# Places of tiles and weights in SBUF, modulo 256 bytes instead of 128

## The diff under test

`LINE` goes from 128 to 256. In the second mixture the high parts of streamed tiles stand at 64 and their low parts at 96, the high parts of weights at 0 and their low parts at 32, modulo 256. To put low weights 32 bytes further, `early`, `late` and `w2` get a padding of `APART` = 8 elements between high and low parts, and `w2` is laid out with all high slots first and all low slots behind. In the first mixture weights go to 0 and streamed tiles to 32. No instruction's operation, operands or order changes.

```diff
@@ -95,8 +95,9 @@
         base = (nc.sbuf_base + 31) // 32 * 32
         size_of = lambda shape: (int(np.prod(shape[1:])) * 4 + 31) // 32 * 32
         top = [base]
-        LINE = 128
-        MOVING1, WEIGHTS1, MOVING, WEIGHTS = 64, 32, 32, 96
+        LINE = 256
+        MOVING1, WEIGHTS1, MOVING, WEIGHTS = 32, 0, 64, 0
+        APART = 8
         behind = lambda at, by: (at - by + LINE - 1) // LINE * LINE + by
 
         def sb(name, shape, dt=f32, at=None):
@@ -125,7 +126,7 @@
         ab = sb("ab", [P, 2, CT])
         ab_hi = sb("ab_hi", [P, 2, CT], f32r)
         ab_lo = sb("ab_lo", [P, 2, CT], f32r)
-        x1_end = top[0] = max(top[0], w2_at + size_of([P, W2_RING, 2, D]))
+        x1_end = top[0] = max(top[0], w2_at + size_of([P, 2, W2_RING * D + APART]))
         const_sb = sb("const_sb", [P, P + SUB + 2])
         ident = const_sb[:, 0:P]
         ident32 = const_sb[:, P:P + SUB]
@@ -191,26 +192,26 @@
         csum, cden, cinv = (sbs(n, [P, E]) for n in ("csum", "cden", "cinv"))
         spot[0] = behind(spot[0], MOVING)
         xs_hi = sbs("xs_hi", [P, NP, TW], f32r)
-        xs_at = spot[0]
+        xs_at = spot[0] = behind(spot[0], MOVING + 4 * APART)
         xs_lo = sbs("xs_lo", [P, NP, TW], f32r)
         xs_sum = sb("xs_sum", [P, NP, TW], at=xs_at)
         xw_at = spot[0]
         xw = sbs("xw", [P, TW])
         w2_first = sb("w2_first", [P, D], at=xw_at)
         spot[0] = behind(spot[0], WEIGHTS)
-        early = sbs("early", [P, 2, EARLY, P], f32r)
+        early = sbs("early", [P, 2, EARLY * P + APART], f32r)[:, :, 0:EARLY * P].rearrange("p s (i c) -> p s i c", c=P)
         end_of(made_at)
         staged = sb("staged", [P, 2, D], at=made_at)
 
         spot = [behind(W_at, WEIGHTS)]
         first_hi = sbs("first_hi", [P, 5, P], f32r)
         end_of(W_at + 2 * size_of([P, D]))
-        spot = [W_at + 2 * size_of([P, D])]
+        spot = [spot[0]]
         first_raw = sbs("first_raw", [P, KD, P])
         spot[0] = behind(spot[0], WEIGHTS)
-        late = sbs("late", [P, 2, NP - EARLY, P], f32r)
+        late = sbs("late", [P, 2, (NP - EARLY) * P + APART], f32r)[:, :, 0:(NP - EARLY) * P].rearrange("p s (i c) -> p s i c", c=P)
         end_of(W_lo_at)
-        spot = [behind(W_lo_at, WEIGHTS)]
+        spot = [behind(W_lo_at, WEIGHTS + 4 * APART)]
         first_at = spot[0]
         first_lo = sbs("first_lo", [P, 5, P], f32r)
         first_sum = sb("first_sum", [P, 5, P], at=first_at)
@@ -220,10 +221,11 @@
         w2_raw = sbs("w2_raw", [P, 3, D])
         end_of(w2_at)
         spot = [w2_at]
-        w2 = sbs("w2", [P, W2_RING, 2, D], f32r)
+        w2 = sbs("w2", [P, 2, W2_RING * D + APART], f32r)[:, :, 0:W2_RING * D].rearrange("p s (i d) -> p i s d", d=D)
         end_of(x1_end)
         spot = [behind(wab_at, MOVING)]
         h_hi = sbs("h_hi", [P, 6, TW], f32r)
+        spot[0] = behind(spot[0], MOVING + 4 * APART)
         h_lo = sbs("h_lo", [P, 6, TW], f32r)
         tb = sbs("tb", [P, 7, TW])
         Pb = [Pb0] + [sbs(f"Pb{i}", [P, 2, TW]) for i in range(1, PB)]
```

## The program it belongs to

```python
# attention: for every step t, S = 768, 4 x 8 heads of 48
y[:, :, t] = einsum('bhd,bhde->bhe', rt, state + u * kt * vt)
state = wt * state + kt * vt
# first mixture, 3072 tokens, D = 384, F = 1024
h = (x @ w1) * (x @ w2) @ w3
x = h @ w_out
# second mixture, E = 8 experts, D = 384, F = 1024
P = exp(x @ w_gate - max), normalised by rows and columns 8 times
for e in range(E):
    out += P[:, e:e+1] * (maximum(x @ w1[e], 0) @ w2[e])
```

## Baseline

| | before |
|---|---|
| median of three runs | 2042.37 us |
| profiled execution | 2041.97 us, span 2040.2 us |
| TensorE matmuls | 2004.2 us, 98% of the span |
| TensorE weight loads | 1670.1 us, 82% |
| VectorE, ScalarE, GpSimd | 66%, 39%, 29% |
| granted TensorE clock | 0.998 |
| HBM traffic | 153 GB/s over the span |

### Profiler output for the unedited kernel

The page is one execution under the profiler, slowest core; times in us unless marked ns, Lnnn a source line. Parts: engine busy times, 40 slices in busy tenths (PEclk is TensorE's granted clock), DMA queues, the critical chain, the costliest instruction groups (busy, mean ns, idle before and its releaser), DMA issues.

```text
span 2040.2 us, 40259 instructions
## 1 busy us (share of the span) xinstructions
PE 2004.2 (98%) x16048; PEld 1670.1 (82%) x16048; DVE 1353.9 (66%) x2123; ACT 791.5 (39%) x1454; POOL 600.2 (29%) x873
## 2 busy tenths in 40 slices
PE   7899999999999999999999999999999999999999
PEld 5699999999887778787878888888877888888887
DVE  4677777773686777786686556655667565566556
ACT  4555555553434333333433333333334333333332
POOL 2376776770574776770030000000020000000000
PEclk9999999999999999999999999999999999999999
DMA  9443343331266677774434444343444344444432
GB/s 220 96 125 108 112 125 110 107 100 29 97 246 231 233 255 256 250 264 167 174 124 160 148 156 157 129 173 132 155 142 134 132 165 157 148 153 137 162 134 94
DMA packets 118521, 316.11 MB, mean 155 GB/s; under 512 B 11856, under 2 KB 45552, under 8 KB 118336
## 3 DMA queue, kind: packets, MB, share of 16 engines
q1 hardware_dynamic: 102432, 259.07, 39.4%
q0 software_dynamic: 14944, 53.68, 7.6%
q10 hardware_dynamic: 960, 0.79, 0.2%
HBM read 239.87 MB, written 71.27 MB: 153 GB/s over the span
## 4 chain that ended last, share of the span: by engine, by line
PE 92%; DVE 4%; issue 2%; ACT 1%; DMA 0%; SPq 0%; POOL 0%; DVEq 0%; ACTq 0%
PE ps L1604 23%; PE ps L1606 23%; PE ps L1605 23%; PE ps L1408 5%; PE ps L1409 4%; PE ps L1410 4%; PE ps L1481 3%; PE ps L1431 2%; PE ps L1520 1%; PE ps L1522 1%; DVE xs_lo L1106 1%; DVE tb L1294 1%; DVE tb L1331 1%; PE ps L1503 1%; PE ps L1443 0%
## 5 line engine op out<-in xcount | busy, mean ns | idle before, releaser
L1021 ACT ACTIVATE h_hi<-tb 128x512 fp32r<-128x512 f32 x378 | 239.0, 632 | 609.7 <-DVE tb L1331 570.5
L1606 PE MATMUL ps<-h_hi,w 128*128 128x512 f32 x1152 | 455.2, 395 | 0.0
L1604 PE MATMUL ps<-h_hi,w 128*128 128x512 f32 x1152 | 453.5, 394 | 0.4 <-DVE h_lo L1299 0.3
L1605 PE MATMUL ps<-h_lo,w 128*128 128x512 f32 x1152 | 451.8, 392 | 0.0
L821 ACT ACTIVATE tb<-ps 128x512 f32<-128x512 f32 x378 | 224.7, 594 | 348.6 <-PE ps L1606 343.2
L1299 DVE SCALAR_TENSOR_TENSOR h_lo<-tb,h_hi 128x512 fp32r<-128x512 f32 x382 | 272.0, 738 | 83.9 <-ACT h_hi L1021 81.0
L1294 DVE TENSOR_TENSOR tb<-ps,tb 128x512 f32<-128x512 f32 x252 | 172.8, 686 | 181.0 <-PE ps L1606 180.4
L1290 DVE TENSOR_TENSOR tb<-tb,ps 128x512 f32<-128x512 f32 x252 | 172.2, 685 | 179.2 <-PE ps L1606 178.8
L1331 DVE SCALAR_TENSOR_TENSOR tb<-tb,Pb 128x512 f32<-128x512 f32 x348 | 258.2, 742 | 25.0 <-DVE tb L1294 0.9
L1604 PEld LDWEIGHTS ps<-h_hi,w 128*128 128x128 f32 x1152 | 216.5, 188 | 51.8 <-issue 3.3
L1605 PEld LDWEIGHTS ps<-h_lo,w 128*128 128x128 f32 x1152 | 216.4, 188 | 49.9
(11 more groups left out here) (158 smaller groups left out, 3278.7 us busy)
## 6 DMA issues: line engine op xcount, KB each, us to landing
early<-w_rows SPq DMA_DIRECT2D x63, 1024.0 KB, 5.5
late<-w_rows SPq DMA_DIRECT2D x63, 896.0 KB, 5.2
w<-w_rows SPq DMA_DIRECT2D x128, 384.0 KB, 4.4
w_rows<-batch POOLq DMA_DIRECT2D x105, 384.0 KB, 3.4
w_rows<-w SPq DMA_DIRECT2D x64, 384.0 KB, 3.5
Pb<-p_rows SPq DMA_DIRECT2D x24, 512.0 KB, 6.1
w_raw<-w POOLq DMA_DIRECT2D x16, 576.0 KB, 6.2
w_raw<-w SPq DMA_DIRECT2D x16, 576.0 KB, 5.8
```

The source lines that it names most:

```text
L1021: nc.scalar.activation(h_hi[:, slot_of(G, b), :], tb[:, t_of(G, b), :], ACT.Relu).then_inc(h_hi_made, 1)
L1604: mm(o, w_hi, x_hi, start=start, stop=False, skip_group_check=True)
L1605: mm(o, w_hi, x_lo, start=False, stop=False, skip_group_check=True)
L1606: return mm(o, w_lo, x_hi, start=False, stop=stop, skip_group_check=True)
```

## Forecast, written ahead of the run

TensorE's matmul pace was taken as the bound; from 8 to 25 us for distances, at most 3 us in the first mixture and nothing for DMA, it took 15 us off: 2027 us, between 1999 and 2043.

## On the chip

About level: a run takes 0.31% more time than it did.

The changed kernel takes 2047.67 us (median of seven runs, 2045.76 to 2048.3) against 2041.44 us for the kernel before in its seven runs. The ratio is 1.0031, with a 95% interval of 1.002 to 1.0042: about 6 us slower. The profiled execution took 2047.67 us with a span of 2045.9 us.

The account below looks back on a forecast made before the run.

Parts of the forecast that it names:

- What bounds it: Where the change acts, TensorE bounds the kernel, busy 98% of the span; only the pace of back-to-back matmuls can change.
- The distance modulo 256: Second mixture: putting h and early triples at 64 instead of 192 saves 5 to 15 ns each, 8 to 25 us.
- The low parts 32 bytes further: The new offset between high and low parts: "nothing here prices them", so no time was given to it.
- The strongest way to the other side: High and low parts in different places collide at each switch, 2 ns for each of 6,345 matmuls: 2055 us; slower 0.14.
- The first mixture: Its 2,592 matmuls of 256 columns keep a distance of 32, so at most 3 us changes there.
- The shorter DMA lines of w2: DMA of w2 moves two lines of 1,536 bytes for one of 3,072; with DMA engines 43% busy, this costs nothing.

## Looking back

### Why the prediction was wrong

The cause of the outcome: the change does two things to the second mixture that pull in opposite directions. Putting every tile 64 bytes from its weights modulo 256 saves time: with that alone, high and low parts at the same place, and the change's places in the first mixture, the kernel took 2031.0 us, 10 us less than the kernel before. Setting the low parts 32 bytes further costs more than that: with the offset, which is the changed kernel itself, it took 2047.7 us. In the second mixture that is 1489.1 us before, 1480.2 us without the offset and 1497.5 us with it, so -8.9 us and +17.2 us make, before rounding, the +8.4 us of the change there; the part before it gives 2.7 us back.

- **What bounds it: right.** It was forecast that only the pace of back-to-back matmuls can move. The changed kernel has the same instructions, the same time lost in pauses (18.4 against 18.5 us), and 1.36 ns more for each of 6,205 steps from one start to the next without a pause, which is the 8.4 us.
- **The distance modulo 256: right, its size at the low end.** It was forecast that tiles 192 bytes from their weights modulo 256 are slower than tiles 64 bytes from them, and that moving them all to 64 saves 8 to 25 us; 15 us went into the sum. With all at 64 and no offset the second mixture took 8.9 us less. With all at 192 (from there the weights 128 bytes further, nothing else changed) the kernel took 2054.9 us, and a triple (the three matmuls of one product) 700.0 ns instead of 686.7. The 15 ns per triple read from a handful of timeline rows were too much for the kernel before: over all its triples without a pause the h products take 692.8 ns and those of xs with `late` 689.1 ns, a difference of 3.7 ns. That layout mixes both distances, so its means cannot give the price of either; the uniform layouts do, 13.3 ns per triple. That the gain still fell into 8 to 25 us is in part luck: 13.3 ns for 1,656 triples would be 22 us, an estimate, and the kernel before was faster than these prices make it.
- **The low parts 32 bytes further: the step that failed.** "Nothing here prices them" was said, and then they stood in the sum with zero. They cost 2.9 ns per matmul in the mean (232.0 against 229.1 ns), 17.2 us in all: with only this offset taken back the kernel went from 2047.7 to 2031.0 us. An unpriced part of a change deserves a wide range on the side where it hurts; the range ended at 2043 us.
- **The strongest way to the other side: it named what cost the time, and was given little weight.** It had high and low parts in different places collide at each switch, for 2 ns per matmul and 2055 us. The price was 2.9 ns in the mean; the end came lower because the gain of the distances, which that sentence left out, was there too. A cost at each switch was not what the traces show: for 64 triples in a row the changed kernel kept the 686.7 ns of the layout without the offset, and at other times 693.3 or 700.0 ns. Slower had been given 14%.
- **The first mixture: small, as forecast.** At most 3 us were forecast, with the distance of 32 bytes taken as kept. Modulo 128 it was; modulo 256 the allocations put `x1`, `ab_hi` and `ab_lo` 160 bytes from their weights before and 32 after, and only `x0` kept its 32. The steps with 256 columns went from 117.7 to 117.2 ns. The changed kernel reached the second mixture 2.7 us sooner in the profiled execution; with the first mixture's new places alone the time was 2041.3 against 2041.2 us, ratio 0.9998 (0.999 to 1.0007), so at most a tenth of a per cent.
- **The shorter DMA lines of w2: free, as forecast.** The kernel of 2031.0 us, without the offset, has them too, 143,097 packets instead of 118,521.

The Trainium skill's page "SBUF — State Buffer" (section "Who interferes with whom") lists two independent read ports of TensorE, one for the streaming operand and one for the weight load, and says that "PE and ACT never wait on anyone". Taken at their word, these leave no way for the places of the two operands to change the time. The measurement decides here: with the weights 128 bytes further and nothing else changed, a matmul's step went from 229.1 to 233.3 ns and the kernel from 2031.0 to 2054.9 us.

What stays open is how an offset makes the steps longer. The distance between the tile that streams and the weights that load beside it does not explain it: in the changed kernel that distance is 64 for all three matmuls of a triple, as in the kernel of 2031.0 us. Two things do differ there: the place changes from one matmul to the next, and the distance between a tile and the weights it is multiplied by is 64, 96 and 32 instead of 64 three times. No run separates the two. Offsets of tiles alone (2048.6 us, 232.0 ns) and of weights alone (2044.6 us, 231.4 ns) each bring most or all of the loss, but each of them also puts one loading weight at another distance (96 or 32) from the tile that streams beside it. It is open as well why the changed kernel falls into one pattern or another, and so what the same offset would cost in another program. Last, the kernel before is faster than the two prices make it: with 79% of its triples at distance 192 and the rest at 64 they give 697 ns, an estimate, and it takes 691.7, with triples down to 683 ns, below the 686.7 ns of the best uniform layout.

### What to carry to other kernels

Where TensorE is fed without waits, the bytes at which its two operands start can be worth 1% of the time: compare layouts by the mean distance of matmul starts, put all streamed tiles at one place modulo 256 and all weights at another, high and low parts alike, and try the distance between the two (64 gave 228.9 ns per 512-column matmul here, 192 gave 233.3). When a change bundles an alignment with an extra offset, try each alone: here the alignment saved 9 us and the offset took 17. And a term that no row prices belongs in the range, not in the sum as zero.

### What the runs showed of the hardware that was not expected

- **A pattern that locks.** With high and low parts 32 bytes apart, one and the same stream of instructions ran triples of 686.7 ns for 44 us, of 693.3 ns for 250 us and of 700.0 ns for 280 us, at a granted clock of 1.00 in all three stretches. The pattern often changed where a matmul was held up, one of them by about 0.08 us, and which of the three steps was the long one changed with it. The difference between two patterns, 6.67 ns, is 16 cycles at 2.4 GHz. Without the offset, at distance 64, 96% of the triples were of the fastest kind. So a pace read from a few rows, or from one stretch, can be off by 1% (the mean over the whole second mixture is 696.0 ns).
- **Distance, not place.** Moving tiles and weights together by 32 bytes left the triple at 686.7 ns and the kernel at 2030.6 us against 2031.0; moving only the weights by 128 bytes gave 700.0 ns and 2054.9 us.
- **Even the best step is above the columns' time.** 512 columns at one column per cycle of 2.4 GHz would be 213.3 ns; the best mean was 228.9 ns at a granted clock of 1.00, with a weight load for each matmul. The Trainium skill's page "TensorE: Matmul & The Clock Gate" (section "Wait — 56ns, not 53.3ns?") gives 2.5 ns on top of the columns' time for back-to-back matmuls; here the best mean is 15.6 ns above the columns' time, and no layout tried removed it.
